# PSUM banks of the raw tiles: three outputs side by side in one bank, a third bank for the first layer's result

## The diff under test

For raw tiles, the three 128-column output blocks go side by side into one bank, `acc[tile index % 2]`, and only the very first matmul of the tile has `start`. The bank `acc[2]` becomes a third bank for the hidden block, which rotates by step % 3, and `up` waits for the gate of step s - 3 instead of s - 2. Raw outputs are read by ScalarE alone: blocks 0 and 1 in one instruction, block 2 in another. VectorE's read of block 1 is gone for raw tiles. The first `down` of tile 1 has no reader to wait for; the first of tile 2 waits for both ScalarE reads of tile 1. Split tiles are unchanged.

```diff
+            def hidden(s, t):
+                banks = (h_ps[0], h_ps[1], acc_ps[2]) if t.raw else h_ps
+                return banks[s % len(banks)][:, 0:t.width]
+
+            def accumulator(t, m):
+                if t.raw:
+                    return acc_ps[t.index % 2][:, m * C:(m + 1) * C]
+                return acc_ps[m][:, 0:t.width]
...
 # ScalarE, read_acc(t)
                         for m in (0, 2):
-                            nc.scalar.activation(acc_out[:, m, 0:t.width], acc_ps[m][:, 0:t.width], ACT.Copy
+                            if t.raw and m == 0:
+                                nc.scalar.activation(acc_out[:, 0:2, 0:C], acc_ps[t.index % 2][:, 0:2 * C].rearrange("p (m c) -> p m c", c=C),
+                                                     ACT.Copy).then_inc(acc_read_act, 1)
+                                continue
+                            nc.scalar.activation(acc_out[:, m, 0:t.width], accumulator(t, m), ACT.Copy
                                                  ).then_inc(acc_read_act, 1)
 # ScalarE and VectorE, gate(s, t, f)
-                        h = h_ps[f % 2][:, 0:t.width]
+                        h = hidden(s, t)
 # VectorE, main loop
-                            if f == 2 and t.index > 0:
+                            if f == 2 and t.index > raws:
                                 read_acc(tiles[t.index - 1])
 # TensorE, up(s, t, f)
-                        wait(pe, h_free, s - 1)
-                        h = h_ps[f % 2][:, 0:t.width]
+                        wait(pe, h_free, s - 2 if t.raw else s - 1)
+                        h = hidden(s, t)
 # TensorE, down(s, t, f)
-                            if f == 0 and m != 1:
+                            if f == 0 and t.index <= raws:
+                                wait(pe, acc_read_act, 2 * (t.index if t.index == raws else t.index - 1))
+                            elif f == 0 and m != 1:
                                 wait(pe, acc_read_act, (t.index - 1) * 2 + 1 + m // 2)
                             elif f == 0:
-                                wait(pe, acc_read_dve, t.index)
-                            acc = acc_ps[m][:, 0:t.width]
+                                wait(pe, acc_read_dve, t.index - raws)
+                            acc = accumulator(t, m)
...
                                 last = nc.tensor.matmul(acc, w_raw[:, f, (KC + m) * P:(KC + m + 1) * P], g_raw[:, raw_place(s), :],
-                                                        start=f == 0, stop=f == FS - 1)
+                                                        start=f == 0 and m == 0, stop=f == FS - 1, skip_group_check=True)
```

More of the change, by code:

```diff
@@ L372, in store @@
                     def store(t):
-                        wait(sp, acc_read_dve, t.index + 1)
+                        wait(sp, acc_read_dve, t.index + 1 - raws)
                         wait(sp, acc_read_act, (t.index + 1) * 2)
@@ L443, in _ @@
                         wait(sp, acc_read_act if m != 1 else acc_read_dve,
-                             LAST.index + 1 if m == 1 else LAST.index * 2 + 1 + m // 2)
+                             LAST.index + 1 - raws if m == 1 else LAST.index * 2 + 1 + m // 2)
                         sp.dma_start(out[LAST.first // CPT, :, m * N:(m + 1) * N], acc_out[:, m, :]).then_inc(stored, 16)
```

## The program it belongs to

```python
def reference(r, k, v, w, u, moe, moe2):          # r, k, v, w: (4, 8, 768, 48)
    for t in range(768):                          # a linear attention with a decaying state
        kt, vt, rt, wt = k[:, :, t], v[:, :, t], r[:, :, t], w[:, :, t]
        cur = einsum('bhd,bhe->bhde', u[None] * kt, vt)
        y[:, :, t] = einsum('bhd,bhde->bhe', rt, state + cur)
        state = wt[:, :, :, None] * state + einsum('bhd,bhe->bhde', kt, vt)
    x = y.transpose(0, 2, 1, 3).reshape(3072, 384)
    h = x @ w_in                                  # (384, 2048)
    g = where(h >= 1, h, where(h <= -1, 0, (h + 1) ** 2 / 4))
    x = g @ w_out                                 # (2048, 384)
    h = x @ w_in2
    return (h / (1 + exp(-1.702 * h))) @ w_out2
```

## The kernel as it stood

| | before |
|---|---|
| time, median of 3 (lowest to highest) | 959.69 us (959.15 to 959.87) |
| profiled execution, its time | 958.98 us |
| profiled execution, its span | 954.6 us |
| TensorE (PE) busy | 930.2 us, 97% |
| VectorE (DVE) busy | 519.3 us, 54% |
| ScalarE (ACT) busy | 455.6 us, 48% |
| GpSimd (POOL) busy | 199.5 us, 21% |
| granted TensorE clock | 0.998 |
| first and last start of a raw `up` matmul | 19.1 and 82.3 us |
| first and last start of a raw `down` matmul | 23.6 and 89.8 us |

### One profiled run, no edit

The page is one execution under the profiler, slowest core; times in us unless marked ns, Lnnn a source line. Parts: engine busy times, 40 slices in busy tenths (PEclk is TensorE's granted clock), DMA queues, the critical chain, the costliest instruction groups (busy, mean ns, idle before and its releaser), DMA issues.

```text
span 954.6 us, 17206 instructions
## 1 busy us (share of the span) xinstructions
PE 930.2 (97%) x6530; PEld 906.0 (95%) x6530; DVE 519.3 (54%) x848; ACT 455.6 (48%) x945; POOL 199.5 (21%) x173
## 2 busy tenths in 40 slices
PE   5999999999999999999999999999999999999996
PEld 4899899999999999999999999999999999999996
DVE  5577868676566665676536763434334343434332
ACT  2666565654555556555457743333343333333332
POOL 5346534333233333332201310000000000000000
PEclk9999999999999999999999999999999999999999
DMA  6722232222211322321005420101010101010000
GB/s 235 288 69 92 64 92 81 95 87 73 85 61 60 93 74 71 105 68 53 5 5 165 124 77 1 50 1 50 1 50 1 51 1 50 1 50 1 25 1 28
DMA packets 37720, 61.69 MB, mean 65 GB/s; under 512 B 3136, under 2 KB 26368, under 8 KB 37632
## 3 DMA queue, kind: packets, MB, share of 16 engines
q1 hardware_dynamic: 37568, 60.51, 19.8%
q10 hardware_dynamic: 64, 0.02, 0.0%
HBM read 48.82 MB, written 9.44 MB: 61 GB/s over the span
## 4 chain that ended last, share of the span: by engine, by line
PE 94%; ACT 2%; DVE 1%; issue 1%; POOL 1%; DMA 1%; SPq 0%; DVEq 0%; ACTq 0%; POOLq 0%
PE acc L1001 40%; PE hid L976 40%; PE att L948 3%; PE att L927 3%; PE att L942 2%; PE hid L971 2%; PE acc L997 2%; PE att L913 1%; PE att L958 1%; PE att L906 1%; PE att L914 1%; DMA rkw<-in_rkw 0%; DVE g_lo L799 0%; ACT act_c L619 0%; ACT w_hi L559 0%
## 5 line engine op out<-in xcount | busy, mean ns | idle before, releaser
L976 PE MATMUL hid<-x_r,w_hi 128*128 128x384 f32 (+1 forms) x1536 | 377.1, 328 | 0.2 <-DVE act_r L789 0.2
L976 PEld LDWEIGHTS hid<-x_r,w_hi 128*128 128x128 f32 x1536 | 272.5, 188 | 0.5 <-issue 0.5
L1001 PE MATMUL acc<-g_hi,w_hi 128*128 128x384 f32 (+1 forms) x768 | 255.4, 333 | 2.5 <-DVE g_lo L799 2.5
L1001 PE MATMUL acc<-g_lo,w_hi 128*128 128x384 f32 (+1 forms) x768 | 251.9, 328 | 0.0
L1001 PE MATMUL acc<-g_hi,w_raw_r 128*128 128x384 f32 (+1 forms) x768 | 251.9, 328 | 0.0
L976 PE MATMUL hid<-x_r,w_raw_r 128*128 128x384 f32 (+1 forms) x768 | 251.8, 328 | 0.0
L799 DVE TENSOR_TENSOR g_lo<-act_r,g_hi 128x384 fp32r<-128x384 f32 (+1 forms) x256 | 165.7, 647 | 90.2 <-ACT g_hi L602 89.8
L602 ACT ACTIVATE g_hi<-act_r 128x384 fp32r<-128x384 f32 (+1 forms) x256 | 130.5, 510 | 139.4 <-DVE act_r L793 73.0
L793 DVE TENSOR_TENSOR act_r<-hid,act_r 128x384 f32<-128x384 f32 x128 | 71.4, 558 | 163.7 <-ACT act_r L624 163.6
L619 ACT ACTIVATE act_c<-hid,one_half 128x384 f32<-128x384 f32 (+2 forms) x160 | 82.1, 513 | 147.3 <-PE hid L976 120.2
L1001 PEld LDWEIGHTS acc<-g_hi,w_hi 128*128 128x128 f32 x768 | 144.4, 188 | 5.8 <-DVE g_lo L799 3.3
(11 more groups left out here) (84 smaller groups left out, 734.7 us busy)
## 6 DMA issues: line engine op xcount, KB each, us to landing
rkw<-in_rkw SPq DMA_DIRECT2D x23, 770.5 KB, 4.4
vv<-in_v SPq DMA_DIRECT2D x24, 512.0 KB, 4.0
w_raw<-in_weights SPq DMA_DIRECT2D x32, 384.0 KB, 4.2
x_scratch<-acc_out SPq DMA_DIRECT2D x24, 192.0 KB, 2.5
rkw<-x_scratch SPq DMA_DIRECT2D x24, 192.0 KB, 3.5
out<-acc_out SPq DMA_DIRECT2D x7, 576.0 KB, 3.3
x_r<-x_r SPq DMA_DIRECT2D x44, 48.0 KB, 2.2
out<-acc_out SPq DMA_DIRECT2D x3, 192.0 KB, 2.3
```

What stands on the lines that cost most here:

```text
L976: last = nc.tensor.matmul(h, w, x[:, kc, part, 0:t.width], start=kc == 0 and n == 0, stop=kc == KC - 1 and n == 2)
L1001: last = nc.tensor.matmul(acc, w, g[:, f % WR, 0:t.width], start=f == 0 and n == 0, stop=f == FS - 1 and n == 2)
```

## On the chip

New time over old: 0.9973, so close to no change.

The changed kernel took 956.37 us (median of 9 runs, 956.06 to 957.91) against 959.28 us for the kernel before (9 runs): a ratio of 0.9973, 95% interval 0.9964 to 0.9983. It is 2.9 us faster, with 1.6 to 3.5 us inside the interval.

The account below looks back on a forecast made before the run. TensorE was taken to bound the kernel, busy 930.2 of 954.6 us. Of 2.0 us gained (1.8 from gate waits, 0.2 at the first split tile) 1.2 was kept: 959.7 - 1.2 = 958.5 us, range 957.3 to 960.1.

Parts of the forecast that it names:

- the 1.2 us that was kept in the sum: Whole kernel: 1.2 of 2.0 us gained reaches the end, the rest lost where TensorE arrives earlier and waits longer for VectorE.
- Four waits, 1.8 us in all, nearly all of which fits into one up block: Raw tiles: up(s) waits for the gate of s - 2; the wait moves behind that up, up to 1.8 us gained.
- 0.2 us more, where the first split tile's up waits for a gate, if TensorE isn't early there: First split tile: 0.2 us gained on top of the 1.8 us, if TensorE isn't early there.
- VectorE loses two copies and doesn't bound, ScalarE's first read gets 0.1 us longer: Raw output reads: ScalarE's first read grows from 0.274 us by 0.1 us, twice; VectorE loses two copies; neither bounds.
- VectorE is full at 80 to 85 and 95 to 100 us, so a part of the gain gets lost there: At 80-85 and 95-100 us: attention and weight splitting don't get shorter, an earlier TensorE waits longer; 1.2 of 2.0 us kept.
- Slower, about 961.8 us, if a wait of 1.4 us or more opens in the first split tiles: First split tiles: shifted attention order opens a 1.4 us wait and the gain is lost, about 961.8 us; slower 0.08.
- Nothing behind the raw tiles but what they hand on: Rest of the program: unstated; the prediction has the change act between 20 and 90 us and split tiles left alone.

## Looking back

### Why the prediction was partly right and came out too small

The forecast was 958.5 us with a range from 957.3; the time was 956.4, below the range. The largest cause of the measured gain is the one that was named: TensorE may run one up block ahead while ScalarE is behind with the gates. With that permission alone taken back, three banks and all else kept, the kernel took 957.6 us against 956.1 on the same chip, and the stretch of the raw tiles went from 45.7 to 47.0 us. That part, 1.27 us, is close to the 1.2 us that was kept in the sum, by luck: the 1.2 came from waits that were thought to vanish and a loss further on, and neither is what happened.

The step that put the forecast outside its range is that the change was taken to act between 20 and 90 us alone. The sum had no term for the rest of the program, and the runs show two there: 0.68 us at the last store, which goes with the number of VectorE's instructions, and about 0.5 us outside the profiled span. With 1.27 us and the 0.18 us below alone, the kernel would have come to 957.8 us, inside the range. Another 0.4 us of the miss is the starting point: the kernel before was put at 959.7 us from three runs and has a median of 959.3 us over nine.

- *Four waits, 1.8 us in all, nearly all of which fits into one up block.* Right for the first two, wrong for the others. The first two are in a row, 0.71 and 0.24 us in the waits view, but from start to start they cost more: the four block intervals around them took 4.19 us before and 2.98 after, 1.21 us less. The waits view, which goes by modelled ends, showed less than the stall cost. The third and fourth wait gave nothing. There the scores of the attention come next, not the down; they need ScalarE's copy of the keys, which stands behind the same backlog. They now wait 0.72 us each, and from the down ahead of the stall to the diagonal's matmul behind it the kernel needs the same time as before (3.31 against 3.29 us at the third). Scores follow the second wait too, but there the changed kernel's key copy started 1.3 us ahead of them and held nothing up. The step that failed here is the assumption that the next need of TensorE after the up is always the down's gate: it was read from the order of up and down and left out what the schedule puts between them.
- *0.2 us more, where the first split tile's up waits for a gate, if TensorE isn't early there.* Not gained; that wait is still 0.2 us.
- *VectorE loses two copies and doesn't bound, ScalarE's first read gets 0.1 us longer.* The size of the read was right (0.385 against 0.274 us). But the second copy did bound: VectorE stood still for 0.58 us before it, until the last raw down, with attention work and a low part of the gate's output (g_lo, which a split down needs) behind it. With the reads alone moved to ScalarE, the first split tile became 0.17 us shorter.
- *VectorE is full at 80 to 85 and 95 to 100 us, so a part of the gain gets lost there.* It didn't. All of the 1.27 us passed through both windows: the stretch behind the raw tiles took 13.27 us with the running ahead and 13.27 and 13.26 us without it. VectorE's work moved forward along with TensorE's; that it was full because it worked at what TensorE's progress had released fits this, but no run separates it. Nor was running ahead tried with VectorE's two reads kept.
- *Slower, about 961.8 us, if a wait of 1.4 us or more opens in the first split tiles.* None did; the longest wait there fell from 1.4 to 1.2 us. The price doesn't add up either: 959.7 + 1.4 is 961.1 us, and the other 0.7 us had no source.
- *Nothing behind the raw tiles but what they hand on.* This went unsaid, and it takes the forecast out of its range. SyncE's wait for the last store was 2.3 us before and 1.6 us after, and the span ended about 0.7 us sooner after the last output read. With only the two VectorE reads moved to ScalarE the kernel took 957.9 against 958.9 us; with two idle memsets added to the changed kernel the wait was 2.5 us again and the time 957.2 us. In all three traces with 848 VectorE instructions an instruction packet of 8 KB fell among the last store's packets, in none of the five with 846. That the end goes with the instruction count is shown by these traces, and the two idle memsets alone brought the late end back; that the packet makes the store late is argued from the thin tail of its traffic. The Trainium skill, "Runtime: NRT & Kernel Launch", section "Instruction fetch mechanics", says that the engines' sequencers fetch the program by DMA in blocks as they run, at a cost that is "mostly hidden". The packets here agree with the fetching; if the packet is what held the store up, its cost was not hidden there.

The rival that side by side accumulators or the third bank make instructions shorter, because engines meet less in a bank, fell: the gates' first instruction on ScalarE took 359 to 362 ns with three banks and 360 ns with two, and raw blocks 0.67 us in either. The Trainium skill, "PSUM — Partial Sum Buffer", section "PSUM bank collisions raise a hardware error", treats two engines in one bank and quadrant as something to order by waits. No run here shows what two such accesses at once would do.

The sum by the traces is 1.27 + 0.18 + 0.68 = 2.1 us, and with some 0.5 us outside the span 2.6 us. The medians say 2.8 to 2.9 with some 1 us of uncertainty either way, and the unchanged kernel put in the place of a changed one came out 0.26 us lower by itself; the rest isn't assigned.

### What to carry to other kernels

A further buffer helps an in-order engine only as far as the next instruction that needs the same late engine: list what comes next at each stall, the odd stages too, since one stall may be followed by other work than the next. Measure stalls by starts of the same instruction in both traces; here the waits view showed 0.71 us where the next block started 0.87 us late. A busy share of 1.0 in a window didn't mean that the window's work couldn't move. When a change comes out some 0.1% off and the traces agree up to the last instruction, look at the start, the end and the instruction packets, and at what lies outside the span, before crediting the idea: an unchanged copy and a copy with a few idle instructions tell that apart.

### What the runs showed of the hardware

The end of this 950 us kernel went with how many instructions VectorE had. In eight traces, with 848 an 8 KB instruction packet ran among the packets of the last store and the wait for that store was 2.3 to 2.5 us; with 846 none did and the wait was 1.6 us. The packet itself took about 0.3 us; the store's last bytes then ran at some 20 GB/s for 0.6 us, against 300 to 400 GB/s for most of the store.

The granted clock of TensorE reached its full level (2.4 GHz) at 17.4 to 18.6 us in three traces and at 23.2 to 24.7 us in five, though in two of these eight, one of each kind, the matmuls up to 19.2 us start within 0.02 us of each other. Two raw up blocks in a row started 0.77 us apart in the three and 1.44 us in the five, so single traces of this kernel differ by over 1 us in their first 36 us.
